# Second phase of a two-layer chain in fp32r halves: branch products by Strassen's seven block products

### What is the reference?

```python
def _attn_ref(q, k, v):                  # (8, 8, 576, 64) each, chunk = 64
    scores = scale * np.matmul(q_c, k_c.transpose(0, 1, 2, 4, 3))
    attn = np.exp(scores - np.max(scores, axis=-1, keepdims=True))
    attn = attn / (np.sum(attn, axis=-1, keepdims=True) + 1e-09)
    return np.matmul(attn, v_c)          # back to (B, H, S, D)

def _moe_ref(x, w_in, w_out):            # (4608, 512), (512, 2048), (2048, 512)
    h = x @ w_in
    g = np.maximum(h, 0.0) + np.log1p(np.exp(-np.abs(h)))
    return g @ w_out

def _moe2_ref(x, w1, w2, w3, w_out):     # (512, 768) x3, (768, 512)
    h = np.maximum(np.maximum(x @ w1, x @ w2), x @ w3)
    return h @ w_out
```

### What was edited?

The 18 branch products of a tile become 9 "quads": 2 output blocks by 2 halves of the 512 contraction rows by 2 halves of 256 tokens, done with Strassen's scheme (the variant with seven block products and shared sums). Each block product has 2 contraction blocks and 3 matmuls each, of 128x128 weights against 128x256 tokens, so a tile has 9 * 7 * 2 * 3 = 378 such matmuls, and the 72 of 512 columns of the output products as before. The sums of weight blocks are made in tiles 1 to 6 of the first phase by ScalarE and VectorE, split, and stored to DRAM (`w_scratch`). In the second phase five quads' weights stay in SBUF and four (`STREAMED`) are read from DRAM again for each tile, 7 transfers of 256 KB per quad. The sums of token blocks are made and split per tile, and the block products are added in PSUM where the scheme allows it, and by VectorE after a copy by ScalarE where not. The pads `skew_a`, `skew_b` and `skew_c` (48 floats each) put the weights 192 bytes off the place of the tokens. The hardware loops of the tiles are unrolled.

```diff
--- before.py
+++ after.py
...
+    HALF = TOK // 2
+    QUADS = MB // 2 * J
+    STREAMED = [2, 4, 6, 8]
+    RESIDENT = [0, 1, 3, 5, 7]
+    M1, M2, M5, M6, M3, M7, M4 = range(7)
+    MADE = [M1, M2, M4, M5, M6, M3, M7]
+    COMBO_F = [0, 1, 3, 4, 5, 7, 8, 9, 11, 12, 13]
...
+    w_scratch = nc.dram_tensor("w_scratch", (QUADS, 7, P, TOK), F32, kind="Internal").ap()
...
+        pair_raw = sb("pair_raw", [P, 2, TOK])
+        combo = sb("combo", [P, 2, HALF], F32R)
+        combo_sum = sb("combo_sum", [P, HALF])
...
+        sb("skew_a", [P, 48], into=ph2)
+        res_win = sb("res_win", [P, 4, 7, 2, HALF], F32R, into=ph2)
...
+        t_hi = sb("t_hi", [P, 7, 2, HALF], F32R, into=ph2)
+        t_lo = sb("t_lo", [P, 7, 2, HALF], F32R, into=ph2)
...
+        m_hi = sb("m_hi", [P, MB, TOK], F32R, into=ph2)
+        m_lo = sb("m_lo", [P, MB, TOK], F32R, into=ph2)
+        w2_hi = sb("w2_hi", [P, MB, TOK], F32R, into=ph2)
+        w2_lo = sb("w2_lo", [P, MB, TOK], F32R, into=ph2)
+        sb("skew_b", [P, 48], into=ph2)
+        res_qkv = sb("res_qkv", [P, 7, 2, HALF], F32R, into=ph2)
...
+        t_sum = sb("t_sum", [P, 2, HALF], into=ph2)
...
+        sb("skew_c", [P, 48], into=ph2)
+        slot = sb("slot", [P, 7, 2, HALF], F32R, into=ph2)
...
...
+        B11, B12 = y_raw[:, 0:2, 0:HALF], y_raw[:, 0:2, HALF:TOK]
+        B21, B22 = y_raw[:, 2:4, 0:HALF], y_raw[:, 2:4, HALF:TOK]
+        t_from = [B11, B21, t_sum[:], B11, B22, B12, t_sum[:]]
...
+            def store_combo(k):
+                sp.wait_ge(combo_split, k + 1)
+                sp.dma_start(w_scratch[k // 7, MADE[k % 7]].rearrange("p (s n) -> p s n", s=2), combo[:].bitcast(F32))\
+                    .then_inc(combo_stored, 16)
...
+            def load_resident(q_):
+                sp.wait_ge(h_ready, FB * (NT - 1) + res_free[q_])
+                for i in range(7):
+                    sp.dma_start(resident[q_][:, i].bitcast(F32), w_scratch[q_, i].rearrange("p (s n) -> p s n", s=2))\
+                        .then_inc(res_loaded[q_], 16)
+            def load_slot(i, q_):
+                sp.dma_start(slot[:, i].bitcast(F32), w_scratch[q_, i].rearrange("p (s n) -> p s n", s=2))\
+                    .then_inc(slot_loaded[i], 16)
+            sp.wait_ge(combo_stored, 16 * 7 * QUADS)
+            load_resident(0)
             for i in range(3):
                 sp.wait_ge(y_stored[i], 16 * Y_SLOT.count(i) * (NT - 1))
...
+            load_y(0)
+            load_resident(1)
+            for i in range(N1, N1 + RAW):
+                load_weights(i)
+            load_resident(7)
+            load_resident(3)
+            load_resident(5)
+            store_y(NT - 1)
+            sp.wait_ge(y_step, KT * FB * NT)
+            for i in range(7):
+                load_slot(i, STREAMED[0])
+            for i in range(N1 + RAW, len(blocks)):
+                load_weights(i)
+            for i in range(3):
+                sp.wait_ge(y_stored[i], 16 * Y_SLOT.count(i) * NT)
+            for t in range(NT):
+                if t < NT - 1:
+                    sp.wait_ge(t_split, 7 * (t + 1))
+                    load_y(t + 1)
+                for c, q_ in enumerate(STREAMED):
+                    if t < NT - 1 or c < len(STREAMED) - 1:
+                        for i in range(7):
+                            sp.wait_ge(prod_done[i], QUADS * t + q_ + 1)
+                            load_slot(i, STREAMED[(c + 1) % len(STREAMED)])
+                for b in range(TB):
+                    sp.wait_ge(out_copied, TB * t + b + 1)
+                    sp.dma_start(out[t, b], stage[:, b % 2]).then_inc(out_stored[b % 2], 16)
...
-            def max_tile(t, first):
-                for m in range(MB):
-                    for j in range(J):
-                        u = J * m + j
-                        if first:
-                            pe.wait_ge(weight_split, N1 + MB + (u - IN_SLOTS if u >= IN_SLOTS
-                                                                else MB * J - IN_SLOTS + u) + 1)
-                        if (not first or m >= 2) and j == 0:
-                            pe.wait_ge(three_done, MB * t + m - 1)
-                        for kt in range(KT):
-                            if m == 0 and j == 0:
-                                pe.wait_ge(y_split, KT * t + kt + 1)
-                            w = slice(P * kt, P * kt + P)
-                            mm = product(max_ps[m % 2][j], wm_hi[u][:, w], wm_lo[u][:, w],
-                                         x_hi0[:, kt], x_lo0[:, kt], kt == 0, kt == KT - 1)
-                        mm.then_inc(branch_ready, 1)
-                for b in range(TB):
-                    if not first or b >= 2:
-                        pe.wait_ge(out_copied, TB * t + b - 1)
-                    tok = slice(P * b, P * b + P)
+            def strassen(t, q_, i, ps, opens):
+                if q_ == 0:
+                    pe.wait_ge(t_split, 7 * t + i + 1)
+                if q_ in STREAMED:
+                    pe.wait_ge(slot_loaded[i], 16 * (len(STREAMED) * t + STREAMED.index(q_) + 1))
+                    w = slot[:, i]
+                else:
+                    if t == 0:
+                        pe.wait_ge(res_loaded[q_], 16 * 7)
+                    w = resident[q_][:, i]
+                for kt in range(2):
+                    hi, lo = w[:, 0, P * kt:P * kt + P], w[:, 1, P * kt:P * kt + P]
+                    pe.matmul(ps, hi, t_hi[:, i, kt], start=opens and kt == 0, stop=False,
+                              skip_group_check=True)
+                    pe.matmul(ps, lo, t_hi[:, i, kt], start=False, stop=False, skip_group_check=True)
+                    mm = pe.matmul(ps, hi, t_lo[:, i, kt], start=False, stop=kt == 1,
+                                   skip_group_check=True)
+                mm.then_inc(prod_done[i], 1)
+            def fourth(t, q_):
+                pe.wait_ge(u3_copied, QUADS * t + q_ + 1)
+                strassen(t, q_, M4, x_ps[q_ % 2], False)
+            def quad(t, q_):
+                n, b = QUADS * t + q_, q_ % 2
+                t0, q0 = earlier(t, q_)
+                if t0 >= 0:
+                    if q0 % J == 0:
+                        pe.wait_ge(c21_copied, MB // 2 * t0 + q0 // J + 1)
+                    else:
+                        pe.wait_ge(c21_maxed, MB * t0 + 2 * (q0 // J) + q0 % J)
+                strassen(t, q_, M1, x_ps[b], True)
+                if t0 >= 0:
+                    pe.wait_ge(c11_done, QUADS * t0 + q0 + 1)
+                else:
+                    pe.wait_ge(y_copied[b], 2 * (NT - 1) + 1)
+                if t > 0 and q_ == 1:
+                    pe.wait_ge(out_copied, TB * t - 1)
+                strassen(t, q_, M2, z_ps[b], True)
+                if t0 >= 0:
+                    pe.wait_ge(c12_done, QUADS * t0 + q0 + 1)
+                if t > 0 and q_ == 1:
+                    pe.wait_ge(out_copied, TB * t)
+                strassen(t, q_, M5, y2_ps[b], True)
+                pe.wait_ge(s1_copied, n + 1)
+                strassen(t, q_, M6, x_ps[b], False)
+                if q_ > 0:
+                    fourth(t, q_ - 1)
+                pe.wait_ge(s5_copied, n + 1)
+                strassen(t, q_, M3, y2_ps[b], False)
+                pe.wait_ge(u2_copied, n + 1)
+                strassen(t, q_, M7, x_ps[b], False)
+            def max_tile(t):
+                for q_ in range(QUADS):
+                    quad(t, q_)
+                for pair in ((0, 1), (2, 3)):
+                    for b in pair:
+                        if b >= 2:
+                            pe.wait_ge((c11_done, c12_done)[b - 2], QUADS * t + QUADS - 1)
+                        elif t > 0:
+                            pe.wait_ge(out_copied, TB * (t - 1) + b + 1)
+                        else:
+                            pe.wait_ge(y_copied[b], 2 * NT)
+                    if t == 0:
+                        pe.wait_ge(weight_split, N1 + MB)
                     for m in range(MB):
-                        if b == 0:
+                        if pair[0] == 0:
                             pe.wait_ge(m_split, MB * t + m + 1)
-                        mm = product(out_ps[b % 2], wout_hi[:, m, tok], wout_lo[:, m, tok],
-                                     w2_hi[m], w2_lo[m], m == 0, m == MB - 1)
-                    mm.then_inc(out_ready, 1)
-            max_tile(0, True)
-            with pe.Fori(1, NT) as t:
-                max_tile(t, False)
+                        for b in pair:
+                            tok = slice(P * b, P * b + P)
+                            mm = product(out_ps[b], m_hi[:, m, tok], m_lo[:, m, tok],
+                                         w2_hi[:, m], w2_lo[:, m], m == 0, m == MB - 1)
+                            if m == MB - 1:
+                                mm.then_inc(out_ready, 1)
+                        if pair[0] == 0 and m == 0:
+                            fourth(t, QUADS - 1)
+            for t in range(NT):
+                max_tile(t)
```

(200 more changed lines are left out.)

208 lines of the change are left out of this document (137 added, 71 removed).

### What did one profiled run look like?

The page is one execution under the profiler, slowest core; times in us unless marked ns, Lnnn a source line. Parts: engine busy times, 40 slices in busy tenths (PEclk is TensorE's granted clock), DMA queues, the critical chain, the costliest instruction groups (busy, mean ns, idle before and its releaser), DMA issues.

```text
span 1460.7 us, 21419 instructions
## 1 busy us (share of the span) xinstructions
PE 1430.9 (98%) x8368; PEld 1177.7 (81%) x8368; DVE 798.7 (55%) x1298; ACT 598.6 (41%) x1005; POOL 126.4 (9%) x118
## 2 busy tenths in 40 slices
PE   5899999999999999999999999999999999999999
PEld 4678888888888888888888888888888888888887
DVE  6887878778787787777875652121212222131211
ACT  4455655656555565655655551211212111121211
POOL 6760000000000000000002920000000000000000
PEclk9899999999999999999999999999999999999999
DMA  6422011111111011110102310101010110101000
GB/s 232 121 89 73 23 44 52 44 54 41 44 51 44 30 65 35 60 44 23 58 1 72 108 51 1 58 0 58 7 50 22 36 57 0 57 0 57 14 14 29
DMA packets 38081, 70.16 MB, mean 48 GB/s; under 512 B 4224, under 2 KB 4224, under 8 KB 38016
## 3 DMA queue, kind: packets, MB, share of 16 engines
q1 hardware_dynamic: 38016, 69.22, 14.4%
HBM read 51.38 MB, written 17.83 MB: 47 GB/s over the span
## 4 chain that ended last, share of the span: by engine, by line
PE 85%; DVE 9%; ACT 3%; issue 2%; DMA 1%; ACTq 0%; SPq 0%; DVEq 0%
PE pair L331 28%; PE pair L333 27%; PE pair L332 27%; DVE probs_t L662 2%; DVE gsum L716 2%; DVE expo L711 2%; DVE gsum L719 2%; PE pair L373 1%; ACT g_hi L502 1%; PE pair L345 1%; ACT gsum L529 1%; ACT expo L524 1%; ACT expo L522 1%; DMA k_sb<-k_dram 1%; DVE row_sum L639 0%
## 5 line engine op out<-in xcount | busy, mean ns | idle before, releaser
L331 PE MATMUL pair<-x_hi,win_hi 128*128 128x512 f32 x1152 | 453.2, 393 | 2.7 <-DVE gsum L719 2.7
L333 PE MATMUL pair<-x_lo,win_hi 128*128 128x512 f32 x1152 | 449.3, 390 | 0.0
L332 PE MATMUL pair<-x_hi,win_lo 128*128 128x512 f32 x1152 | 449.2, 390 | 0.0
L331 PEld LDWEIGHTS pair<-x_hi,win_hi 128*128 128x128 f32 x1152 | 216.7, 188 | 49.9 <-DVE gsum L719 3.7
L333 PEld LDWEIGHTS pair<-x_lo,win_hi 128*128 128x128 f32 x1152 | 216.7, 188 | 45.6
L332 PEld LDWEIGHTS pair<-x_hi,win_lo 128*128 128x128 f32 x1152 | 216.8, 188 | 44.1
L331 PE MATMUL pair<-g_hi,wout_hi 128*128 128x512 f32 x576 | 224.3, 389 | 0.4 <-DVE g_lo L674 0.4
L332 PE MATMUL pair<-g_hi,wout_lo 128*128 128x512 f32 x576 | 224.1, 389 | 0.0
L333 PE MATMUL pair<-g_lo,wout_hi 128*128 128x512 f32 x576 | 224.1, 389 | 0.0
L502 ACT CAST g_hi<-gsum 128x512 fp32r<-128x512 f32 x144 | 89.4, 621 | 280.6 <-DVE gsum L719 271.5
L762 DVE TENSOR_TENSOR branch_max<-pair,first_branch 128x512 f32<-128x512 f32 x54 | 37.4, 692 | 294.0 <-PE pair L333 276.6
(11 more groups left out here) (71 smaller groups left out, 1349.2 us busy)
## 6 DMA issues: line engine op xcount, KB each, us to landing
q_sb<-q_dram SPq DMA_DIRECT2D x36, 256.0 KB, 3.3
k_sb<-k_dram SPq DMA_DIRECT2D x36, 256.0 KB, 3.8
v_sb<-v_dram SPq DMA_DIRECT2D x36, 256.0 KB, 3.1
out_dram<-stage SPq DMA_DIRECT2D x36, 256.0 KB, 2.0
y_scratch<-stage SPq DMA_DIRECT2D x32, 256.0 KB, 2.2
y_raw<-y_scratch SPq DMA_DIRECT2D x32, 256.0 KB, 3.2
raw<-w_out_dram SPq DMA_DIRECT2D x22, 256.0 KB, 2.8
raw<-w_max_dram SPq DMA_DIRECT2D x18, 256.0 KB, 2.6
```

What stands on the lines that cost most here:

```text
L331: pe.matmul(ps, w_hi, x_hi_, start=start, stop=False)
L332: pe.matmul(ps, w_lo, x_hi_, start=False, stop=False)
L333: return pe.matmul(ps, w_hi, x_lo_, start=False, stop=stop)
```

### How long did it take before?

| what | value |
|---|---|
| time, median of 3 runs | 1463.67 us (1461.31 to 1467.81) |
| the profiled execution's own time | 1462.51 us |
| its span | 1460.7 us |
| TensorE matmul busy | 1430.9 us (98%) |
| TensorE weight load busy | 1177.7 us (81%) |
| VectorE busy | 798.7 us (55%) |
| ScalarE busy | 598.6 us (41%) |
| DMA | 70.16 MB, mean 48 GB/s |
| granted TensorE clock, mean | 0.996 of full speed |

### Faster or slower?

The edit cost 7.8% of the run time.

The changed kernel took 1579.24 us (median of 4 runs, 1575.3 to 1580.76) against 1464.11 us before: ratio 1.0781, 95% interval 1.0748 to 1.0813. It is 115 us slower.

What follows compares the result with a forecast made beforehand. The prediction took TensorE to bound the second phase. From 1463.7 us it took off 31 us for faster branch matmuls and gave back 7 us for seam and weight sums: 1440 us, range 1408 to 1490, with 0.66 for faster.

Steps and rivals of the forecast that it cites:

- term for the weight sums in the first phase: First phase: the sums add DVE and ACT work to an engine at 72%, costing perhaps 1 us of TensorE waits.
- The pace of a half-width matmul: Second phase, branch products: 107 + 13 = 120 ns a matmul, 45.4 us a tile, 31 us less in nine tiles.
- the break-even: Second phase: at 129 ns per branch matmul the change would already gain nothing.
- The seam: Between the phases: some 5.5 MB of loads queue up in the last 15 us, a wait of about 6 us.
- the streaming: Second phase: four quads a tile stream 1.8 MB in about 10 us each, 180 GB/s, which should just hold.
- The strongest way to the other side: Second phase: weight load and swap do not hide, a pair takes 140 ns, branches 52.9 us a tile, time 1507 us.

### Why was the prediction wrong?

**The outcome and its cause.** The change made the kernel 115 us slower, 1579.2 against 1464.1 us, though what it was meant to speed up, the second phase, became 36.8 us shorter (554.0 against 590.8 us in the traces). The first phase became 149.6 us longer, because the rounding of each weight sum (the first phase prepares the second phase's weights beside its own work) was put into ScalarE's instruction order directly behind the logarithm of a block, while its conditions (VectorE's end of the same block, VectorE's split of the previous sum, and that sum's 2.0 us store out of the only buffer) were met only later. ScalarE stood still 276.3 us in 60 waits, and with it the softplus chain of the next block. With VectorE's part of the same work done one step earlier, so that ScalarE finds its input made and its buffer empty, and nothing left out, the kernel took 1435.3 us: 144 us less. With the order left as it was and only the store taken out of the chain it took 1473.1 us, so 106 of the 144 us hang on the store in that order, and the other 38 us on the order of ScalarE and VectorE alone.

**The step that failed.** The prediction's term for the weight sums in the first phase failed: it counted them as work for an engine that was 72% busy, "perhaps 1 us of TensorE waits", and the first phase became 149.6 us longer. As work they were cheap: made one step earlier they cost 7.9 us, and with all of them in place, spread over seven tiles and kept off the first three blocks of a tile, the kernel took 1427.7 us, against 1427.4 us with no sums at all. What the prediction did not read was the order: for each new instruction, where it stands in its engine's queue, what it waits for there, when that is ready, and what stands behind it. The listing has this: the rounding of sum k waits for the store of sum k-1, that store for a split that VectorE does after its last step of the same block. In the kernel before, ScalarE already stood idle at that spot, 1.8 us on average:

```profile
ACT g_hi L502 <- DVE gsum L719: 234.6, 127, 3.1
```

That idle time ended when VectorE's last step did, and only then did the split and the 2.0 us store begin. In the changed kernel the wait came to 4.6 us, and a block such as the one from 170.60 to 178.43 us took ScalarE 7.8 us, longer than the 5.4 us that TensorE needs for it.

**Idle time became clock time too.** TensorE's own waits for VectorE rose from 13.1 to 118.5 us over the execution, which is 105 of the 149.6 us. The largest group, before and in the changed kernel:

```profile
PE pair L373 <- DVE x_lo L667: 5.5, 9, 1.9
```

```profile
PE pair L474 <- DVE x_lo L869: 93.9, 21, 5.8
```

The other 44 us are busy time: the first phase's matmuls, the same in number, kept TensorE busy for 887.2 us in place of 843.2 us. This goes with a lower granted clock, 0.93 from 99 to 838 us against 1.00 before. One place in the timeline of the changed kernel shows how:

```profile
199.06 1.13 PE L474 MATMUL pair<-probs_t,v_sb 64*64 64x64 f32 x32 [4.98 <-DVE x_lo L869]
...
202.42 0.63 PE L432 MATMUL pair<-x_hi,win_hi 128*128 128x512 f32 x1
202.85 0.63 PE L433 MATMUL pair<-x_hi,win_lo 128*128 128x512 f32 x1
203.27 0.45 PE L434 MATMUL pair<-x_lo,win_hi 128*128 128x512 f32 x1
203.56 0.40 PE L432 MATMUL pair<-x_hi,win_hi 128*128 128x512 f32 x1
203.80 0.40 PE L433 MATMUL pair<-x_hi,win_lo 128*128 128x512 f32 x1
```

TensorE waited 4.98 us; behind that, 512-column matmuls start 0.43 us apart, the pace of the 1.2 GHz level, until 203.27 us, and 0.24 us apart and soon 0.23, the pace of 2.4 GHz, from 203.56 us on. The Trainium skill, "TensorE: Matmul & The Clock Gate", section "What's actually happening", says that the default state is throttled and that activity releases the throttle; this trace agrees. That the clock is all of the 44 us was not measured by itself; with VectorE's work made one step earlier, both the long waits and the lower clock are gone.

**The pace of a half-width matmul: right, and partly by luck.** The prediction put 120 ns where half of the 512-column pace would be 113 ns and the break-even 129 ns, from the slope of recorded weight loads, about 107 ns for 128 columns, with 13 ns on top. The pace was 117.7 ns (378 x 0.1177 = 44.5 us a tile in place of 48.9, so 40 us in nine tiles instead of 31). But at 256 columns this number does not tell what sets the pace: 256 columns at 2.4 GHz are 107 ns as well, and with the same 13 ns the columns alone would also have given 120 ns. Only fewer columns part the two: with 192 in place of 256 the pace fell just to 111.5 ns, where the columns alone would have given, by estimate, 80 + 11 = 91 ns. So something other than the columns holds it there, most likely the 128x128 weight load as the prediction had it, and a further cut in columns buys little; no run changed the load itself. The Trainium skill, page "TensorE: Matmul & The Clock Gate", section "LDWEIGHTS (loading the stationary operand)", gives a load as columns / 1.2 ns, by which I estimate 107 ns for 128 columns; the measured 111.5 ns lies 5 ns above it. The Trainium skill, same page, section "Back-to-back issue gap", says that in a stream the spacing is set by both operations, which agrees; its figure for 512 columns, some 131 ns, does not hold here, where the pace is 226.5 ns.

**The seam and the streaming: right in kind, small in size.** Some 6 us were put down for TensorE's wait between the two phases. The sum does not come out: 5.5 MB at 224 GB/s are 24.6 us, of which 15 us were to be hidden, so 9.6 us. TensorE stood idle 0.7, 1.4, 0.8 and 0.4 us there, 3.3 us in all, and only the 0.4 us are put down to a transfer of weights. Streaming four of the nine quads' weights from DRAM in each tile, at up to 180 GB/s, was to hold, and held: all DMA of the second phase came to 157 GB/s on average, and with these loads left out (one measurement) the kernel took 1434.2 us, beside 1434.5 us with them.

**The strongest way to the other side** was named as a pair of load and matmul at 140 ns. The time did go up, but not that way: the pace was 117.7 ns. A loss in the first phase beyond the 1 us was not weighed at all.

### What carries over to other kernels?

When a change slips extra work in beside a TensorE that is always busy, don't add up busy shares: write down, for each added instruction, its place in its engine's order, the last event it waits for there, and what stands behind it. A wait on something produced later in the same step, or on a store out of a single buffer, holds all that follows; make the input a step ahead, and all but 7.9 us of the loss was gone here; keep the work off the places where TensorE still waits, and it was free (1427.7 us with it, 1427.4 us without; ratios to the kernel before 0.9753 and 0.9754). Strassen's seven products do pay for fp32r matmuls of 256 columns, by 2.5% of this kernel's time. Narrower ones would gain little: at 192 columns, with a 128x128 weight load each, a matmul took only 6 ns less.

### What did the runs show of the hardware that was not expected?

- The place of weights and tokens in SBUF matters for TensorE's pace: with the two 192 bytes apart (modulo 2048 bytes) a 256-column fp32r matmul starts every 117.7 ns, at the same place every 120.0 ns, 7.9 us in the kernel's time. The output product's operands moved with the tokens in that run, and the reason was not tested.
- With the weight sums on GpSimd, VectorE's 128x512 operations with both inputs in SBUF were longer on average (702 to 752, 692 to 737 and 692 to 726 ns), while the one that also reads PSUM stayed at 692 ns. Moving the sums to this idle engine gained nothing, 1436.5 against 1434.5 us; whether the longer operations are the reason was not tested.
